# Powers on another engine, constants in 16 bits, a shorter first table and gates as a diagonal: a linear attention with experts and a gated layer

### What does this kernel compute?

```python
for b in range(nb):                       # blocks of 64 tokens
    intra = (q_b @ k_b.T * Dmask) @ v_b   # Dmask[i, j] = lam ** (i - j) for i >= j, else 0
    out_b = intra + (q_b * lam ** (pos + 1)) @ kv_state
    kv_state = lam ** 64 * kv_state + (k_b * lam ** (63 - pos)).T @ v_b
x = out.transpose(0, 2, 1, 3).reshape(1536, 512)

logits = x @ w_gate + modality_bias[modality_id]
e_idx = argmax(logits); gate = softmax(logits)[e_idx]
out[mask_e] = gate * (relu(x[mask_e] @ w1[e]) @ w2[e])      # w1: 8 x 512 x 1024

h = x @ w_in                                                # 512 x 2048
y = (h * clip(h + 3, 0, 6) / 6) @ w_out
```

### What does the change do?

- The powers of the decay rates come from ScalarE (copies with a scale), for one group of two pairs before the first step and for the other after it; before, GpSimd made all of them. The masks of heads 4 to 7 are loaded after the second group.
- Triangle, ones and lane numbers are loaded as 16-bit numbers; before, they were part of the 32-bit constants and VectorE converted them. What is used on one partition alone is loaded for one partition. The tokens' biases move from step 5 to step 3.
- The gates are split into three 16-bit parts on GpSimd, after they are spread over the tiles; the sorted gates become a diagonal matrix, and one product transposes and weighs the rows.
- For the first two slots VectorE computes only their experts before the attention ends; the second slot's column comes later, and the first slot's column is the constant 0.
- At the attention's end the first four transpositions and their high parts stand between the last steps.

```diff
-    c = np.zeros((P, C_SIDX + n_slots * E), np.float32)
+    n_slots = B * (-(-S // F_slot) + E - 1)
...
+    half = np.zeros((P, 3 * P), np.float32)
+    half[:, H_TRI:H_TRI + P] = np.triu(np.ones((P, P)), 1)
+    half[:, H_ONE:H_ONE + P] = 1.0
+    half[:, H_LANE:H_LANE + P] = np.arange(P) - P
+    half = (half.view(np.uint32) >> 16).astype(np.uint16).view(np.int16)
+    row = np.concatenate([np.tril(np.ones((E, E))).reshape(-1), np.repeat(np.arange(n_slots), E)])
+    return {"cst": c, "half": half, "row": row.astype(np.float32).reshape(1, -1)}
...
-            sp.wait_ge(s_pw, 9)
+            load_qk(2)
+            load_kv(2)
+            sp.wait_ge(s_pz, 2)
+            sp.wait_ge(s_pw, 15)
             load_mask(2)
             load_mask(3)
-            load_qk(2)
-            load_kv(2)
-            load_mask(4)
-            load_mask(5)
             sp.dma_start(cst[:, :], cst_in).then_inc(s_cst, 16)
             sp.wait_ge(s_wgz, 1)
             sp.dma_start(wg[:, :, 0:E], w_gate.rearrange("(c p) e -> p c e", p=P)).then_inc(s_sml, 16)
             load_qk(3)
             load_kv(3)
-            load_mask(6)
-            load_mask(7)
+            sp.wait_ge(s_pw, 29)
+            for h in range(4, H):
+                load_mask(h)
+            sp.dma_start(half[:, :], half_in).then_inc(s_cst, 16)
+            sp.dma_start(row[:, :], row_in).then_inc(s_cst, 16)
             sp.dma_start(mod_raw[:, :, :], mod_id.rearrange("(t p) w -> p t w", p=P)).then_inc(s_mod, 16)
             sp.dma_start(biases[:, :, :], mod_bias.rearrange("m e -> (m e)").partition_broadcast(P)
                          .rearrange("p (m e) -> p m e", m=2)).then_inc(s_mod, 16)
@@ -309,7 +318,7 @@
                 load_qk(n)
                 load_kv(n)
 
-            def load_weights(pairs_before, p, up, down, between=None):
...
+            sp.wait_ge(s_first, 1)
+            load_slot(0, first_e)
+            load_slot(1, first_e)
             sp.wait_ge(s_tab, 1)
-            load_slot(0, tab0, first_rows)
-            load_slot(1, tab0)
...
-            pool.memset(powers[:, :, 0:P - 1], 0.0)
-            pool.memset(powers[:, :, P - 1:P], 1.0).then_inc(s_pw, 1)
-            pool.wait_ge(s_lam, 16)
-            pool.tensor_copy(powers[:, :, P], lam_row).then_inc(s_pw, 1)
-            for b in range(7):
-                n = 1 << b
-                pool.wait_ge(s_pw, b + 2)
-                pool.tensor_tensor(powers[:, :, P + n:P + 2 * n], powers[:, :, P:P + n],
-                                   powers[:, :, P + n - 1:P + n].to_broadcast([P, NPAIR, n]), ALU.mult).then_inc(s_pw, 1)
+            pool.memset(powers[:, :, 0:P - 1], 0.0).then_inc(s_pz, 1)
+            pool.memset(powers[:, :, P - 1:P], 1.0).then_inc(s_pz, 1)
+
             def decayed_queries(n):
...
+            def sorted_gate_parts(b):
+                shape = [P, NTB, NTB]
+                pool.wait_ge(s_gate, b + 1)
+                pool.tensor_tensor(gate_rest[:, 0, :, :], in_tile[:, :, :],
+                                   gate[:, :].unsqueeze(2).to_broadcast(shape), ALU.mult).then_inc(s_gp, 1)
+                pool.wait_ge(s_gp, 5 * b + 1)
+                pool.tensor_copy(gate_parts[:, :, 0, :], gate_rest[:, 0, :, :]).then_inc(s_gp, 1)
+                pool.wait_ge(s_gp, 5 * b + 2)
+                pool.tensor_tensor(gate_rest[:, 1, :, :], gate_rest[:, 0, :, :], gate_parts[:, :, 0, :], ALU.subtract)\
+                    .then_inc(s_gp, 1)
+                pool.wait_ge(s_gp, 5 * b + 3)
+                pool.tensor_copy(gate_parts[:, :, 1, :], gate_rest[:, 1, :, :]).then_inc(s_gp, 1)
+                pool.wait_ge(s_gp, 5 * b + 4)
+                pool.tensor_tensor(gate_parts[:, :, 2, :], gate_rest[:, 1, :, :], gate_parts[:, :, 1, :], ALU.subtract)\
+                    .then_inc(s_gp, 1)
+
...
-            def weigh(t):
-                act.wait_ge(s_ids, 2 * (t // NTB) + 2)
-                act.wait_ge(s_srt[t % 4], 16 * (t // 4 + 1))
-                tt = t % NTB
-                act.activation(rows[:, tt, :], rows[:, tt, :], ACTF.Copy, scale=gate_s[:, tt:tt + 1]).then_inc(s_xg, 1)
-
...
+            def pair_powers(group):
+                for b in range(7):
+                    n = 1 << b
+                    for i in range(2):
+                        pair = 2 * group + i
+                        act.wait_ge(s_pw, 14 * group + 2 * b + i if b else 1)
+                        act.activation(powers[:, pair, P + n:P + 2 * n], powers[:, pair, P:P + n], ACTF.Copy,
+                                       scale=powers[:, pair, P + n - 1:P + n]).then_inc(s_pw, 1)
+
+            act.wait_ge(s_lam, 16)
+            act.activation(powers[:, :, P], lam_row, ACTF.Copy).then_inc(s_pw, 1)
+            pair_powers(0)
             decayed_keys(0)
             for t in range(0, NH + 2):
+                if t == 1:
+                    pair_powers(1)
                 if t + 1 < NH:
                     decayed_keys(t + 1)
                 if 0 <= t - 1 < NH:
@@ -515,22 +546,16 @@
                     store_rows(t - 2)
                 if t == 11:
                     exponentials(0)
-                if t == NH:
+                if t == NH - 1:
                     w_hi_part(0, 0, 0, 0)
-
-            for t in range(4):
-                sorted_hi(t)
-            weigh(4)
+                if t >= NH:
+                    sorted_hi(2 * (t - NH))
+                    sorted_hi(2 * (t - NH) + 1)
             w_hi_part(0, 0, 0, 1)
             w_hi_part(0, 1, 0, 0)
 
             def slot(s, index=None):
...
-                dve.tensor_copy(tri_b[:, :], cst[:, C_TRI:C_TRI + P])
-                dve.tensor_copy(one_b[:, :], cst[:, C_ONE:C_ONE + P])
-                dve.tensor_copy(lane_b[:, :], cst[:, C_LANE:C_LANE + P])
...
                 link(dve.tensor_scalar(mx[:, :], mx[:, :], 1e-9, None, ALU.add))
-                link(dve.reciprocal(gate[:, :], mx[:, :]))
-                link(dve.tensor_copy(g_part[:, 0, :], gate[:, :]))
-                link(dve.tensor_tensor(g_rest[:, :], gate[:, :], g_part[:, 0, :], ALU.subtract))
-                link(dve.tensor_copy(g_part[:, 1, :], g_rest[:, :]))
-                link(dve.tensor_tensor(g_part[:, 2, :], g_rest[:, :], g_part[:, 1, :], ALU.subtract))
-                for z in range(3):
-                    ins = dve.tensor_tensor(gate_parts[:, :, z, :], in_tile[:, :, :],
-                                            g_part[:, z, :].unsqueeze(2).to_broadcast(sq), ALU.mult)
-                ins.then_inc(s_hot, 1)
-
-            def sorted_gates(b):
+                dve.reciprocal(gate[:, :], mx[:, :]).then_inc(s_gate, 1)
+
+            def gate_diagonals(b):
+                wide = [P, NTB, P]
                 dve.wait_ge(s_sid, 2 * b + 2)
-                dve.tensor_copy(gate_s[:, :], ps[:, BR, R_GATE:R_GATE + NTB]).then_inc(s_ids, 1)
-
-            kthr = cst[0:1, C_KTHR:C_KTHR + E * KMAX].rearrange("p (e k) -> p e k", e=E)
-            tri8 = cst[0:1, C_TRI8:C_TRI8 + E * E].rearrange("p (a b) -> p a b", a=E)
-            sidx = cst[0:1, C_SIDX:C_SIDX + NALL * E].rearrange("p (s e) -> p s e", e=E)
...
+            def first_experts():
+                link(dve.tensor_tensor(f2[:, :, :], sidx[:, 0:KMAX, :], s_incl_e[:, 0:1, :].to_broadcast([1, KMAX, E]),
+                                       ALU.is_ge))
+                link(dve.tensor_reduce(first_ef[:, :], f2[:, :, :], axis=AXX, op=ALU.add))
+                dve.tensor_copy(first_e[:, :], first_ef[:, :]).then_inc(s_first, 1)
+
+            def second_column():
+                link(dve.scalar_tensor_tensor(f1[:, :], s_excl_e[:, 0, :], 1.0, f2[:, 1, :], ALU.is_le, ALU.subtract))
+                link(dve.scalar_tensor_tensor(f1[:, :], shift_e[:, 0, :], float(SLOT), f1[:, :], ALU.add, ALU.mult))
+                link(dve.tensor_reduce(second_f[:, :], f1[:, :], axis=AXX, op=ALU.add))
+                dve.tensor_copy(second_col[:, :], second_f[:, :]).then_inc(s_col, 1)
 
...
-                if t == 5:
+                if t == 3:
...
                     lanes(0)
+                    gates(0)
+                if t == 13:
+                    token_ids(0)
                     expert_slots(0)
-                if t == 13:
-                    first_slots()
-                    token_ids(0)
-                if t == 14:
-                    gates(0)
-            sorted_gates(0)
+                    first_experts()
+            gate_diagonals(0)
...
-            def results_lo(s, column):
-                col = dve.value_load(column, min_val=0, max_val=T)
+            def results_lo(s, column=None):
+                col = 0 if column is None else dve.value_load(column, min_val=0, max_val=T)
...
-            def weigh(t):
-                dve.wait_ge(s_srt[t], 16)
-                dve.tensor_scalar(rows[:, t, :], rows[:, t, :], gate_s[:, t:t + 1], None, ALU.mult).then_inc(s_xd4, 1)
-
...
-            dve.wait_ge(s_ids, 2)
-            weigh(0)
-            weigh(1)
-            logit_rows(1)
```

(182 more changed lines are left out.)

72 lines of the change are left out of this document (25 added, 47 removed).

### What did one profiled run look like?

The page is one execution under the profiler, slowest core; times in us unless marked ns, Lnnn a source line. Parts: engine busy times, 40 slices in busy tenths (PEclk is TensorE's granted clock), DMA queues, the critical chain, the costliest instruction groups (busy, mean ns, idle before and its releaser), DMA issues.

```text
span 501.5 us, 7881 instructions
## 1 busy us (share of the span) xinstructions
PE 477.8 (95%) x2930; PEld 410.1 (82%) x2933; DVE 260.1 (52%) x456; ACT 204.0 (41%) x319; POOL 52.3 (10%) x65
## 2 busy tenths in 40 slices
PE   5979977999899999999999999999999999999995
PEld 2667865999899999998888888888888888888883
DVE  7475896668654444535543345455433545543331
ACT  2253526433563434425433344444334435433331
POOL 5262250005000000000000000300000030000003
PEclk9898999999999999999999999999999999999999
DMA  6995959736524233342233222423322242220002
GB/s 171 254 364 177 287 160 300 260 111 184 169 85 160 93 126 126 106 145 84 90 124 120 87 84 85 167 85 112 128 96 86 84 167 86 96 72 0 2 0 84
DMA packets 48339, 65.41 MB, mean 130 GB/s; under 512 B 4784, under 2 KB 32304, under 8 KB 48304
## 3 DMA queue, kind: packets, MB, share of 16 engines
q1 hardware_dynamic: 39840, 55.11, 33.3%
q0 software_dynamic: 1920, 6.29, 3.7%
q10 hardware_dynamic: 6544, 3.54, 2.3%
HBM read 58.25 MB, written 6.29 MB: 129 GB/s over the span
## 4 chain that ended last, share of the span: by engine, by line
PE 85%; DVE 7%; SPq 2%; issue 2%; DMA 1%; POOL 1%; ACT 1%; ACTq 0%; DVEq 0%
PE ps L1086 13%; PE ps L1118 13%; PE ps L1120 13%; PE ps L1088 13%; PE ps L1087 13%; PE ps L1119 13%; PE ps L988 1%; PE ps L984 1%; PE ps L957 1%; PE ps L1080 1%; DVE am L656 1%; DMA kv_in<-in_kv 1%; DVE st L673 1%; DVE tri_b L636 1%; PE ps L1048 1%
## 5 line engine op out<-in xcount | busy, mean ns | idle before, releaser
L821 DVE TENSOR_TENSOR w_lo<-w_raw,w_hi 128x1024 fp32r<-128x1024 f32 x80 | 94.6, 1222 | 64.1 <-ACT w_hi L498 64.0
L1086 PE MATMUL ps<-x_hi,w_hi 128*128 128x512 f32 (+2 forms) x320 | 120.3, 376 | 2.5 <-DVE h_lo L860 1.5
L1088 PE MATMUL ps<-x_hi,w_lo 128*128 128x512 f32 (+2 forms) x320 | 119.2, 372 | 0.0
L1087 PE MATMUL ps<-x_lo,w_hi 128*128 128x512 f32 (+2 forms) x320 | 118.8, 371 | 0.0
L498 ACT ACTIVATE w_hi<-w_raw 128x1024 fp32r<-128x1024 f32 x80 | 80.5, 1052 | 52.1 <-PE ps L1120 51.3
L912 DVE SCALAR_TENSOR_TENSOR stage<-stage,ps 128x512 f32<-128x512 f32 x48 | 33.0, 687 | 100.9 <-ACT stage L578 100.1
L578 ACT ACTIVATE stage<-ps,half 128x512 f32<-128x512 f32 x48 | 33.0, 688 | 117.3 <-PE ps L1088 117.3
L1118 PE MATMUL ps<-w_hi,h_hi 128*128 128x512 f32 x192 | 75.9, 395 | 0.0
L1120 PE MATMUL ps<-w_hi,h_lo 128*128 128x512 f32 x192 | 75.5, 393 | 0.0
L1119 PE MATMUL ps<-w_lo,h_hi 128*128 128x512 f32 x192 | 74.8, 389 | 0.0
L1086 PEld LDWEIGHTS ps<-x_hi,w_hi 128*128 128x128 f32 x320 | 60.0, 188 | 11.1 <-issue 1.7
(11 more groups left out here) (149 smaller groups left out, 466.7 us busy)
## 6 DMA issues: line engine op xcount, KB each, us to landing
w_raw<-in_moe_w SPq DMA_DIRECT2D x32, 512.0 KB, 4.3
w_raw<-in_moe_w_in SPq DMA_DIRECT2D x24, 512.0 KB, 3.4
w_raw<-in_moe_w_out SPq DMA_DIRECT2D x24, 512.0 KB, 4.7
qk_in<-in_qk SPq DMA_DIRECT2D x16, 384.0 KB, 5.1
kv_in<-in_kv SPq DMA_DIRECT2D x15, 384.0 KB, 5.3
x_scratch<-stage ACTq DMA_DIRECT2D x16, 192.0 KB, 5.0
cst<-in_cst SPq DMA_DIRECT2D x1, 428.0 KB, 5.1
kv_in<-in_kv ACTq DMA_DIRECT2D x1, 384.0 KB, 4.0
```

Source lines behind the costliest of these rows:

```text
L821: dve.tensor_tensor(w_lo[p % 2][:, part, :], w_raw[p % 4][:, part, :], w_hi[p % 2][:, part, :].bitcast(F32), ALU.subtract).then_inc(s_wlo, 1)
L1086: pe.matmul(bank_out, sh_, mh_, start=(z == 0), stop=False)
L1087: pe.matmul(bank_out, sh_, ml_, start=False, stop=False)
L1088: ins = pe.matmul(bank_out, sl_, mh_, start=False, stop=(z == len(pairs) - 1))
```

### How long did it take before?

| what | value |
|---|---|
| times of three runs | 503.56, 507.89, 508.87 us; median 507.89 us |
| profiled execution: time, span | 503.31 us, 501.5 us |
| busy share of PE, DVE, ACT, POOL | 95%, 52%, 41%, 10% |
| PE busy, 0 to 20 us | 13.90 us |
| PE busy, 20 to 40 us | 16.11 us |
| PE busy, 40 to 60 us | 20.00 us |
| PE busy, 60 to 80 us | 16.24 us |
| PE busy, 80 to 100 us | 17.69 us |
| PE busy, 120 to 140 us | 18.51 us |
| PE busy, 180 to 500 us | 315.40 us of 320 |

### What happened to the run time?

Change in run time: -0.71%.

The kernel after took 501.65 us (median of 17 runs, 500.50 to 503.22) and the kernel before 505.45 us (17 runs, 502.99 to 508.87); the ratio is 0.9929, with a 95% interval from 0.9908 to 0.9950. At some 505 us that is about 3.6 us gained. The two profiled executions took 503.31 and 500.86 us, with spans of 501.5 and 499.0 us.

What follows compares the result with a forecast made beforehand. TensorE was taken to bound the kernel from the expert slots on, waiting on others in the first 130 us; 3.5 + 2 + 3 - 1 - 0.5 - 1 = 6 us gained, plus about 1 us, gave 501 us, from 496 to 505.5 us.

Steps and rivals of the forecast that it cites:

- The prediction's first term: In the attention, three conversions to 16 bits and TensorE's wait for masked scores vanish with 16-bit constants loaded: 3.5 us gained.
- The second: At the gates, splitting moves to GpSimd, shrinking a 1.72 us conversion and TensorE's 1.17 us wait for states: 2 us gained.
- The third: At the attention's end, gates in the transposition and mixed order remove the wait for weighed rows: 3 us gained.
- The start: Between first steps, powers on ScalarE, then masks, constants and biases ahead of the fifth load of keys and values: 1 us lost.
- Products in place of transpositions: Over twelve tiles of rows, full products instead of transpositions, four of which took 0.66 us: 1 us lost.
- VectorE's longer chain at the first slot's end: First slot's end: VectorE's chain through the table gains the wide diagonal and loses a register load: 0.5 us lost.
- the queue's shorter constants: In the load queue, shorter constants: about 1 us more gained, on top of the 6 us sum.
- The forecast gain of 7 us: Whole kernel: the terms' sum of 6 us gained, with about 1 us more for the queue's shorter constants.
- A gain of over 1%: Whole kernel: faster by over 1%, chance 0.6; within 1% had 0.34, slower by over 1% 0.06.

### Why was the prediction right, and where its sum was not?

**The outcome and its main cause.** 501 us and a gain were forecast; 501.65 us and a ratio of 0.9929 were measured. The largest single gain, 4.47 us between TensorE's products for the logits of the fifth and the sixth attention step (7.64 to 3.17 us), did not come from 16-bit constants or less work on VectorE. It came from moving VectorE's block for the tokens' biases, which began with three conversions of constants, from the sixth attention step to the fourth, out of the time in which GpSimd clears the padding. With the conversions alone taken out of the kernel before, the time stayed (ratio 1.0015, 0.9988 to 1.0042); with the conversions kept and only GpSimd's second clearing moved two steps, the stretch fell to the same 3.17 us and the kernel took 0.9917 (0.9886 to 0.9948) of the time before, as much as the whole change as far as the intervals tell. The block's move was not run by itself. In the kernel before, GpSimd's timeline had told it already:

```profile
30.76 1.00 POOL L377 TENSOR_TENSOR qsT<-qk_in,powers 128x384 f32<-128x384 f32 x1 [2.18 <-PE ps L988]
31.70 1.43 POOL L384 MEMSET x_hi<- 128x1600 f32 x1
33.07 1.43 POOL L385 MEMSET x_lo<- 128x1600 f32 x1
```

The first conversion began at 30.93 us, while the product ran, and ended at 34.58 us, 0.08 us after the second memset. The Trainium skill, page "SBUF — State Buffer", section "Who interferes with whom", says that VectorE's copies, casts and tensor_scalar instructions can need a port pair that GpSimd shares, and that the one that comes second "fully blocks". The trace agrees: 3.65 us for a cast that takes 0.21 us when GpSimd is quiet. The masked scores, with one input in PSUM, kept their 1.02 us for two beside the memsets.

**The prediction's first term, 3.5 us for three slow conversions: near in size, wrong in cause.** The step that failed is to take an instruction's duration for its own cost. The stretch shrank by 4.47 us; with the conversions gone but the block left in its step it kept 6.07 of 7.64 us, and the kernel's time did not fall. Of the 4.47 us, 3.12 us are TensorE's two waits (2.63 us for the masked scores, 0.49 us for the states). The rest is the step behind them, which the prediction had counted in, at a lower granted clock: 0.50 (1.2 of 2.4 GHz) from 40 to 42 us in the kernel before, where four products take 0.69 us instead of 0.39 us.

```profile
38.99 0.62 PE L968 MATMUL ps<-kv_in,kd 128*64 128x64 f32 x8 [0.49 <-DVE st L673]
39.35 0.69 PE L988 MATMUL ps<-am,kv_in 128*64 128x128 f32 x4
```

**The second, 2 us for splitting the gates on GpSimd: 3.43 us** (12th to 15th logits, 13.11 to 9.68 us). The first table's work and the gate's splitting moved away from these steps together, and were not tried apart. The kernel before converted the gates once in each batch, 128x6 numbers each time (shortest, median, longest in ns):

```profile
L730 DVE CAST g_part<-gate x2: 173/948/1723, 69.7 to 113.5; 128x6 bf16<-128x6 f32 x2
```

1.72 us in the batch in which it ran beside GpSimd's gathers and decayed queries, and 0.17 us in the other. The long one ended at 71.47 us, GpSimd's product at 71.43 us: it looks like the same blocking, and was not tested.

**The third, 3 us at the attention's end for gates in the transposition: 0.93 us.** The wait for weighed rows, 1.75 us, went away. But ScalarE's first splitting of weights was put ahead of the last features, waits 1.35 us for its load and takes 1.06 us, and the four tiles before the first product cost TensorE more as products: in the trace two tiles took 1.95 us as 16 instructions, where a tile's four transpositions took 0.60 us. This is read from the trace; moving the splitting back was not tried.

**The start, forecast at 1 us lost: 3.4 us** (the fifth logits at 37.42 us instead of 34.04 us). The mechanism was named, powers on ScalarE and masks, constants and biases ahead of the fifth step's loads; the 1 us was not worked out from a row. What the order costs shows in the queue of the kernel after:

```profile
11.28 0.43 SPq L287 DMA_DIRECT2D kv_in<-in_kv  x1
13.94 3.55 SPq L291 DMA_DIRECT2D mask<-powers  x4
...
21.46 0.38 SPq L281 DMA_DIRECT2D qk_in<-in_qk  x1
```

Between 11.71 and 21.46 us no load of queries, keys or values is issued, and from 15 to 20 us the kernel after moved 50 GB/s and the kernel before 252 GB/s. With powers and order of loads put back, and the late constants issued later, the kernel took 0.9854 (0.9804 to 0.9905) of the time before and the sixth logits came at 37.71 us instead of 40.59 us. Powers, order of masks and place of the constants were undone together; which of them weighs more stays open. Two smaller remedies gave less than was expected of them. With the first logits no longer waiting for the constants' row (2.47 us), the first product came 1.43 us later, not earlier, in the profiled runs; with the fifth step's loads also ahead of the constants, 1.36 us earlier. In both TensorE waited a few us later for these loads, and behind the wait its granted clock was 0.50 for some 6 us (27 to 33 us, and 24 to 30 us), an estimate of 2.8 and 2.6 us lost: a step took 6.27 us, and 6.10 us without a wait inside it, where the kernel after takes 3.50 us at a granted clock of 1.00. A wait at the start costs more than its length where the clock falls behind it.

**Products in place of transpositions, forecast at 1 us lost over twelve tiles: 3.3 us from the first product to the end.** The price of four transpositions was read, 0.66 us, but not what a product of full precision is: two instructions with a weight load each, so that by the starts around it a tile takes 0.89 us instead of 0.44 us, and eight of the twelve stand between TensorE's products, where nothing hides them: 8 x 0.45 = 3.6 us. With those eight transposed again and weighed on ScalarE, which has time there, the kernel took 0.9893 (0.9848 to 0.9939) of the time before, and the stretch behind the first product shrank from 420.4 to 417.2 us.

**Two small terms.** 0.5 us lost was forecast for VectorE's longer chain at the first slot's end; TensorE's wait there fell from 1.5 to 1.1 us. About 1 us gained was forecast for the queue's shorter constants; no run tried them alone, and the first logits came 3.05 us later.

**Why the time still fell inside the range.** The forecast gain of 7 us was twice the measured one of about 3.6 us. It was taken from 507.89 us, the median of three runs; 17 runs of the kernel before have their median at 505.45 us. The two errors met, and that the time came within 1 us of the forecast is luck. A gain of over 1% had been given the highest chance, 0.6; it was 0.7%.

### What carries over to other kernels?

When a small instruction has a large duration, look at what the other engines do in that time before it is called slow: if its end falls on the end of another engine's instruction, moving one of them may be the whole remedy, and may be one line. On an engine that sets the pace, replacing a cheap operation there by a dearer one to spare an engine with idle time was a loss here, whatever the spared engine's row said. Before moving small loads in front of large ones, look at how long the queue then issues no large load, and at the bandwidth of that stretch. When a wait is removed and the gain does not come, look for the next wait and at the granted clock behind it.

### What did the hardware show that was not expected?

- A VectorE instruction held up by GpSimd is held through a row of GpSimd instructions, not through one: from 30.93 us over a product and two memsets to 34.58 us.
- Four masks of 64 KB, each read from one row in overlapping pieces, kept the DMA engines 0.66 busy at 50 GB/s for 5 us, beside little else. In the run with the fifth step's loads right behind them, the first of these was read 6.4 us after its issue began (17.54 to 23.94 us); the median load of its kind there took 5.0 us from issue to landing.
- A weight load for a transposition takes 141 ns, and for a 32-bit product of the same 128x128 shape 192 ns, and a product has two of them.
- Behind waits of 2.63 and 0.49 us the granted clock was 0.50 from 40 to 42 us in the kernel before; with the conversions gone, behind 2.25 and 0.49 us, it stayed at 1.00.
